# Block products of the first MLP matmul: seven in place of eight, on tiles of twice the tokens

### What does this kernel compute?

```python
def reference(q, k, v, moe_w_ch1, moe_w_ch2, moe2_U, moe2_V, moe2_w_ch1, moe2_w_ch2):
    x = attention(q, k, v)                 # softmax(q k^T / 8), masked by blocks of 64 rows
    x = x.transpose(0, 2, 1, 3).reshape(4, 576, 512)
    # first layer
    u = x + real(fft(fft(x, axis=1), axis=2))
    un = (u - mean(u)) / sqrt(var(u) + 1e-6)        # over the 512 columns
    x = u + maximum(un @ moe_w_ch1, 0) @ moe_w_ch2
    # second layer
    u = x + (x.transpose(0, 2, 1) @ moe2_U @ moe2_V).transpose(0, 2, 1)
    return u + maximum(u @ moe2_w_ch1, 0) @ moe2_w_ch2
```

### What was edited?

A chunk is now six tiles (768 tokens), and slabs are taken in pairs. The product of a pair, W (256 channels x 512) by X (512 x 768 tokens), is cut into 2x2 blocks on each side. Eight block products would give its four result blocks; the new code takes seven (Winograd's form), each of 6 matmuls of 384 columns, from the blocks and from sums of blocks:

- weights, by GpSimd for each pair: S1 = A21 + A22, S2 = S1 - A11, S3 = A11 - A21, S4 = A12 - S2
- input, by GpSimd once for each chunk: T1 = B12 - B11, T2 = B22 - T1, T3 = B22 - B12, T4 = T2 - B21
- results, by VectorE for each pair: C11 = P1 + P2, U2 = P1 + P6, U3 = U2 + P7, C21 = U3 - P4, C22 = U3 + P5, C12 = U2 + P5 + P3

Each product has a PSUM bank out of a ring of four; ScalarE copies P1 out, VectorE adds the others. The order on TensorE is P1 P2 P6 P7 P4 P5 P3. A group is two pairs of products followed by the second product of their four slabs for six tiles, which goes through a ring of three banks and is added to `x_flat` tile by tile in each group. `in_hi` and `in_lo` hold the seven input operands of one chunk and have no second buffer; weights are loaded from HBM again for each chunk, into rings of two. The loops are written out. The mixing of the second layer is spread over the groups of the first chunks.

```diff
-CT = 3
+CT = 6
 CHUNKS = NF // CT
 CN = CT * P
+HN = CN // 2
+KH = KD // 2
+PER_CHUNK = SLABS // 4
+GROUPS = 2 * CHUNKS * PER_CHUNK
+RING = 3
...
-        def pe_f1(pe, n, slab, parity):
...
+        A11, A12, A22, S1, S2, S3, S4 = range(7)
+        B11, B21, B22, T1, T2, T3, T4 = range(7)
+        RING_BANKS = (0, 5, 4, 6)
+        F2_BANK = 1
+        P1, P2, P6, P7, P4, P5, P3 = range(7)
+        def product_bank(q, n):
+            return psum[RING_BANKS[(7 * q + n) % 4]][:, 0:HN]
...
+        def wait_bank_read(pe, q, n):
+            pe.wait_ge((p1_done, c11_done, u2_done, u3_done, c21_done, c22_done, c12_done)[n], q + 1)
+        def pe_product(pe, q, n, a, b):
+            m = 7 * q + n - 4
+            if m >= 0:
+                wait_bank_read(pe, *divmod(m, 7))
+            dst = product_bank(q, n)
+            for kd in range(KH):
+                for w, x in ((w1_hi, in_hi), (w1_hi, in_lo), (w1_lo, in_hi)):
+                    mm = nc.tensor.matmul(dst, w[:, q % 2, a, kd, :], x[:, b, kd, :],
+                                          start=kd == 0 and w is w1_hi and x is in_hi,
+                                          stop=kd == KH - 1 and w is w1_lo)
+            mm.then_inc(product, 1)
+        def pe_pair(pe, q, between):
+            C = q // (2 * PER_CHUNK)
+            fresh = q % (2 * PER_CHUNK) == 0
+            pe.wait_ge(w1_lo_done, 3 * q + 1)
+            if fresh:
+                pe.wait_ge(in_lo_done, 7 * C + B11 + 1)
+            pe_product(pe, q, P1, A11, B11)
+            if fresh:
+                pe.wait_ge(in_lo_done, 7 * C + B21 + 1)
+            if q == 0:
+                pe.wait_ge(u_low_done, NF)
+                pe.wait_ge(odd_copied, NF)
+            pe_product(pe, q, P2, A12, B21)
+            between(0)
+            pe.wait_ge(w1_lo_done, 3 * q + 3)
+            if fresh:
+                pe.wait_ge(in_lo_done, 7 * C + T2 + 1)
+            pe_product(pe, q, P6, S2, T2)
+            if fresh:
+                pe.wait_ge(in_lo_done, 7 * C + T3 + 1)
+            pe_product(pe, q, P7, S3, T3)
+            between(1)
+            if fresh:
+                pe.wait_ge(in_lo_done, 7 * C + T4 + 1)
+            pe_product(pe, q, P4, A22, T4)
+            pe_product(pe, q, P5, S1, T1)
+            between(2)
+            pe_product(pe, q, P3, S4, B22)
+        def act_p1(act, q):
+            wait_product(act, q, P1)
+            if q:
+                act.wait_ge(u2_done, q)
+            nc.scalar.activation(sum_p1[:, :], product_bank(q, P1), ACT.Copy).then_inc(p1_done, 1)
+        def dve_c11(dve, q):
+            dve.wait_ge(p1_done, q + 1)
+            wait_product(dve, q, P2)
+            nc.vector.tensor_tensor(sum_c11[:, :], sum_p1[:, :], product_bank(q, P2), ALU.add).then_inc(c11_done, 1)
+        def dve_u2(dve, q):
+            if q:
+                dve.wait_ge(h_lo_done, 4 * q)
+            wait_product(dve, q, P6)
+            nc.vector.tensor_tensor(sum_u2[:, :], sum_p1[:, :], product_bank(q, P6), ALU.add).then_inc(u2_done, 1)
...
+        def dve_c21(dve, q):
+            dve.wait_ge(u3_done, q + 1)
+            wait_product(dve, q, P4)
+            nc.vector.tensor_tensor(sum_c21[:, :], sum_u3[:, :], product_bank(q, P4), ALU.subtract
+                                    ).then_inc(c21_done, 1)
...
+        def dve_c12(dve, q):
+            dve.wait_ge(u4_done, q + 1)
+            wait_product(dve, q, P3)
+            nc.vector.tensor_tensor(sum_u2[:, :], sum_u2[:, :], product_bank(q, P3), ALU.add).then_inc(c12_done, 1)
...
+        def dve_h_lo(dve, q, n):
+            dve.wait_ge(h_hi_done, 4 * q + n + 1)
+            src, at = hidden(q, n)
+            nc.vector.scalar_tensor_tensor(h_lo[at], src, 0.0, h_hi[at].bitcast(F32), ALU.max, ALU.subtract
+                                           ).then_inc(h_lo_done, 1)
+        def pe_f2(pe, G, i, r):
+            if r == 0 and CT * G + i >= RING:
+                pe.wait_ge(x_added, CT * G + i - RING + 1)
+            pe.wait_ge(w2_lo_done, 4 * G + 2 * r + 2)
+            pe.wait_ge(h_lo_done, 4 * (2 * G + r) + (2 if i < RING else 4))
+            for s in (2 * r, 2 * r + 1):
+                for a, b in ((h_hi, w2_hi), (h_hi, w2_lo), (h_lo, w2_hi)):
+                    m = nc.tensor.matmul(psum[F2_BANK + i % RING][:, :], a[:, s, P * i:P * i + P], b[:, s, :],
+                                         start=s == 0 and a is h_hi and b is w2_hi, stop=s == 3 and a is h_lo)
+            if r:
+                m.then_inc(f2_done, 1)
...
+        def pool_w1_sums(pool, q):
+            pool.wait_ge(w1_in[q % 2], 16 * (q // 2 + 1))
+            if q:
+                pool.wait_ge(w1_lo_done, 3 * q)
+            a = w1_raw[:, q % 2, :, :, :]
+            a11, a12, a21, a22 = (a[:, i, KH * k:KH * k + KH, :] for i in range(2) for k in range(2))
+            s1, s2, s3, s4 = (s_tmp[:, n, :, :] for n in range(4))
+            nc.gpsimd.tensor_tensor(s1, a21, a22, ALU.add).then_inc(s_step, 1)
+            nc.gpsimd.tensor_tensor(s3, a11, a21, ALU.subtract).then_inc(s_step, 1)
+            pool.wait_ge(s_step, 4 * q + 1)
+            nc.gpsimd.tensor_tensor(s2, s1, a11, ALU.subtract).then_inc(s_step, 1)
+            pool.wait_ge(s_step, 4 * q + 3)
+            nc.gpsimd.tensor_tensor(s4, a12, s2, ALU.subtract).then_inc(s_step, 1)
...
+        def act_w1_hi(act, q, n):
+            if n == 0:
+                act.wait_ge(w1_in[q % 2], 16 * (q // 2 + 1))
+                if q > 1:
+                    act.wait_ge(product, 7 * (q - 1))
+            if n == 2:
+                act.wait_ge(s_step, 4 * q + 4)
...
+        def pool_t(pool, C, n):
+            t1, t2 = (t_tmp[:, m, :, :] for m in range(2))
+            dst, a, b = ((t1, block_of_xT(0, 1), block_of_xT(0, 0)), (t2, block_of_xT(1, 1), t1),
+                         (t1, block_of_xT(1, 1), block_of_xT(0, 1)), (t2, t2, block_of_xT(1, 0)))[n]
+            nc.gpsimd.tensor_tensor(dst, a, b, ALU.subtract).then_inc(t_step, 1)
+        def act_in_hi(act, C, n):
+            if n >= T1:
+                act.wait_ge(t_step, 4 * C + n - T1 + 1)
+            else:
+                act.wait_ge(xT_done, CT * C + (CT if n == B22 else RING))
+                if C and n == B11:
+                    act.wait_ge(product, 14 * PER_CHUNK * C)
+            nc.scalar.activation(in_hi[:, n, :, :], in_part(n), ACT.Copy).then_inc(in_hi_done, 1)
...
+                for G in range(GROUPS):
+                    k, g, normed, more = next_tiles(G)
+                    for t in range(4 * G, 4 * G + 2):
+                        pool_w2_lo(pool, t)
+                    q = 2 * G + 2
+                    if q < 2 * GROUPS:
+                        pool_w1_sums(pool, q)
+                    for t in range(4 * G + 2, 4 * G + 4):
+                        pool_w2_lo(pool, t)
+                    if q < 2 * GROUPS:
+                        for n in range(3):
+                            pool_w1_lo(pool, q, n)
+                    if g == PER_CHUNK - 1 and more:
+                        for n in range(4):
+                            pool_t(pool, k // CT, n)
+                    if q < 2 * GROUPS:
+                        pool_w1_sums(pool, q + 1)
+                        for n in range(3):
+                            pool_w1_lo(pool, q + 1, n)
+                    if normed and g == 1:
+                        for n in range(2):
+                            pool_rstd(pool, k // RING + n)
...
+                for n in range(7):
+                    act_in_hi(act, 0, n)
+                for G in range(GROUPS):
+                    k, g, normed, more = next_tiles(G)
+                    later = more and g == PER_CHUNK - 1
+                    q = 2 * G
+                    act_w2_hi(act, 4 * G)
+                    act_p1(act, q)
+                    act_w2_hi(act, 4 * G + 1)
+                    if G == 0:
+                        act.wait_ge(u_high_done, NF)
+                    if later:
+                        act_in_transposed(act, k + RING)
+                        act_in_transposed(act, k + RING + 1)
+                    act_h_hi(act, q, 0)
+                    act_h_hi(act, q, 1)
+                    if later:
+                        act_in_transposed(act, k + RING + 2)
+                    act_h_hi(act, q, 2)
+                    act_h_hi(act, q, 3)
+                    act_p1(act, q + 1)
+                    act_w2_hi(act, 4 * G + 2)
+                    act_w2_hi(act, 4 * G + 3)
+                    if G < GROUPS - 1:
+                        for n in range(3):
+                            act_w1_hi(act, q + 2, n)
+                    for n in range(4):
+                        act_h_hi(act, q + 1, n)
+                    if later:
+                        for n in range(7):
+                            act_in_hi(act, k // CT, n)
+                    if G < GROUPS - 1:
+                        for n in range(3):
+                            act_w1_hi(act, q + 3, n)
...
+                for n in range(7):
```

(198 more changed lines are left out.)

460 lines of the change are left out of this document (173 added, 287 removed).

### What does the profiler show before the change?

The page is one execution under the profiler, slowest core; times in us unless marked ns, Lnnn a source line. Parts: engine busy times, 40 slices in busy tenths (PEclk is TensorE's granted clock), DMA queues, the critical chain, the costliest instruction groups (busy, mean ns, idle before and its releaser), DMA issues.

```text
span 1093.7 us, 17568 instructions
## 1 busy us (share of the span) xinstructions
PE 1075.2 (98%) x6028; PEld 938.8 (86%) x6028; DVE 403.6 (37%) x803; ACT 491.1 (45%) x1086; POOL 665.5 (61%) x591
## 2 busy tenths in 40 slices
PE   5999999999999999999999999999999999999998
PEld 4888888669999989999899995999989999899997
DVE  5899977674223232232322114332121121211211
ACT  5777766223434334443344333444434444344332
POOL 6577896256666666666665652555656556565664
PEclk9999999999999999999999999999999999999999
DMA  7657765361000000000001430000000000000000
GB/s 240 182 182 199 209 197 143 104 231 49 1 1 1 1 1 1 1 0 0 0 0 40 135 118 17 1 1 30 1 1 30 1 29 0 0 29 0 29 1 30
DMA packets 24364, 61.06 MB, mean 56 GB/s; under 512 B 2994, under 2 KB 2996, under 8 KB 24040
## 3 DMA queue, kind: packets, MB, share of 16 engines
q1 hardware_dynamic: 24216, 59.88, 17.7%
q10 hardware_dynamic: 80, 0.29, 0.1%
HBM read 43.65 MB, written 4.72 MB: 44 GB/s over the span
## 4 chain that ended last, share of the span: by engine, by line
PE 91%; POOL 4%; DMA 2%; issue 1%; SPq 1%; DVE 0%; ACT 0%; POOLq 0%; DVEq 0%
PE banks_ps L579 37%; PE banks_ps L593 36%; PE banks_ps L417 3%; PE banks_ps L286 3%; PE banks_ps L1262 3%; PE banks_ps L366 2%; PE banks_ps L1283 2%; PE banks_ps L717 2%; PE banks_ps L608 1%; POOL q_pair L896 1%; DMA fold_rev<-fold_mid 1%; POOL q_pair L891 1%; DMA raw<-kq 1%; PE banks_ps L360 1%; POOL k_high L893 1%
## 5 line engine op out<-in xcount | busy, mean ns | idle before, releaser
L633 POOL TENSOR_TENSOR w_lo<-w_raw,w_hi 128x512 fp32r<-128x512 f32 x192 | 248.8, 1296 | 266.4 <-ACT w_hi L629 266.4
L664 DVE SCALAR_TENSOR_TENSOR h_lo<-banks_ps,h_hi 128x384 fp32r<-128x384 f32 x192 | 107.1, 558 | 545.3 <-ACT h_hi L660 545.3
L642 POOL TENSOR_TENSOR w_lo<-w_raw,w_hi 128x512 fp32r<-128x512 f32 x192 | 247.4, 1288 | 42.3 <-ACT w_hi L638 41.2
L579 PE MATMUL banks_ps<-inT_hi,w_hi 128*128 128x384 f32 x768 | 260.6, 339 | 0.0
L579 PE MATMUL banks_ps<-inT_hi,w_lo 128*128 128x384 f32 x768 | 258.7, 337 | 0.0
L579 PE MATMUL banks_ps<-inT_lo,w_hi 128*128 128x384 f32 x768 | 257.8, 336 | 0.0
L593 PE MATMUL banks_ps<-w_hi,h_lo 128*128 128x512 f32 x576 | 227.8, 396 | 0.0
L593 PE MATMUL banks_ps<-w_lo,h_hi 128*128 128x512 f32 x576 | 227.4, 395 | 0.0
L593 PE MATMUL banks_ps<-w_hi,h_hi 128*128 128x512 f32 x576 | 224.9, 390 | 0.0
L660 ACT ACTIVATE h_hi<-banks_ps 128x384 fp32r<-128x384 f32 x192 | 94.5, 492 | 265.2 <-PE banks_ps L579 265.2
L638 ACT ACTIVATE w_hi<-w_raw 128x512 fp32r<-128x512 f32 x192 | 121.0, 630 | 155.4 <-PE banks_ps L593 155.4
(11 more groups left out here) (118 smaller groups left out, 1073.9 us busy)
## 6 DMA issues: line engine op xcount, KB each, us to landing
raw<-kq SPq DMA_DIRECT2D x32, 576.0 KB, 5.0
v_sb<-v_tiles SPq DMA_DIRECT2D x16, 320.0 KB, 3.6
q_mask<-q_pair SPq DMA_DIRECT2D x32, 144.0 KB, 2.6
w_raw<-w1a SPq DMA_DIRECT2D x16, 256.0 KB, 5.0
x_flat<-x_raw SPq DMA_DIRECT2D x8, 512.0 KB, 6.7
w_raw<-w2a SPq DMA_DIRECT2D x16, 256.0 KB, 6.1
w_raw<-w1b SPq DMA_DIRECT2D x16, 256.0 KB, 2.7
w_raw<-w2b SPq DMA_DIRECT2D x16, 256.0 KB, 3.0
```

Of the source, the lines that this page charges most:

```text
L579: m = nc.tensor.matmul(hid_ps[r][:, 0:CN], a[:, r, kd, :], b[:, parity, kd, :], start=kd == 0 and b is inT_hi and a is w1_hi, stop=kd == K ...
L633: nc.gpsimd.tensor_tensor(w1_lo[:, slab % 2, :, :], w1_raw[:, slab, :, :], w1_hi[:, slab % 2, :, :].bitcast(F32), ALU.subtract).then_inc(w ...
L642: nc.gpsimd.tensor_tensor(w2_lo[:, slab % 2, :], w2_raw[:, slab, :], w2_hi[:, slab % 2, :].bitcast(F32), ALU.subtract).then_inc(w2_lo_done, 1)
L664: nc.vector.scalar_tensor_tensor(h_lo[:, slab % 2, :], hid_ps[slab % 2][:, 0:CN], 0.0, h_hi[:, slab % 2, :].bitcast(F32), ALU.max, ALU.sub ...
```

### How long did it take before?

| | us |
|---|---|
| median of three runs (lowest, highest) | 1097.68 (1097.57, 1098.89) |
| the profiled execution | 1095.52, span 1093.7 |
| TensorE matmuls busy | 1075.2 (98%) |
| GpSimd busy | 665.5 (61%) |
| ScalarE busy | 491.1 (45%) |
| VectorE busy | 403.6 (37%) |

### What happened to the run time?

Run time stayed within half a per cent, down by 0.44%.

| | before | after |
|---|---|---|
| median, us | 1097.52 | 1093.1 |
| profiled execution (span), us | 1095.52 (1093.7) | 1093.89 (1092.0) |
| TensorE matmuls busy, us | 1075.2 | 1046.2 |
| VectorE busy, us | 403.6 | 735.9 |
| GpSimd busy, us | 665.5 | 722.6 |

The ratio of the times is 0.9956, 95% interval 0.994 to 0.9971: faster by 0.4%, where 4% was forecast. Some executions have TensorE at half clock for tens of microseconds in the transform, ahead of the changed code; medians include them, ratios and ranges leave them out.

A forecast was written before the change was run, and what follows sets the result against it. The prediction took TensorE to bound the kernel where the change acts. It summed 1097.7 - 50.4 (matmuls) + 6.5 (start) + 2 (small waits) - 1.4 (end) = 1054.4, predicting 1054 us, range 1048 to 1068.

The forecast's parts named there:

- VectorE's and GpSimd's work hides: Off the path, per pair: GpSimd 9.7 us and VectorE 8.2 us, ScalarE less, hidden behind 15.7 us of TensorE.
- 288 matmuls of 384 columns go, 50.4 us: First product: 7 x 6 matmuls replace 8 x 6 in 48 pairs; at 0.175 us each, 50.4 us less, all on the path.
- A bank has three other products, 3.2 us, to be read in: Block products: each bank can be read during three other products, 3.2 us, so the reading hides.
- The input operands of later chunks hide behind 16.7 us of second product: Chunk borders: preparing the seven operands of later chunks adds no time, covered by 16.7 us of second product.
- 2 us were allowed for all small waits: Chunk borders and mixing: 2 us added on the path for small waits.
- 6.5 us of idle TensorE at the start: Before the first chunk: nothing covers the seven operands; P6 to P4 wait for the T1 to T4 chain, 6.5 us added.
- 1.4 us less at the end: After the last matmul: one addition remains in place of three in 2.05 us, 1.4 us less.
- The way to a slower kernel that had been named: VectorE's additions come late, TensorE idles 1.05 us in each of 48 pairs: about 1114 us; slower by over 0.2%, chance 0.03.

### Why the gain of 43 us came out as 4

The main cause: the step "VectorE's and GpSimd's work hides" failed. The new form puts the sums of the hidden block in SBUF, so h_lo, the rounding rest of that block, has both inputs there, and such a VectorE instruction waits for a GpSimd instruction in flight. h_lo took 1130 and 805 ns where 560 ns were assumed, 185 us in all in place of 107. At the end of a chunk VectorE was late by it, and TensorE stood 2.7 to 2.9 us for a bank of the second product. With three of the four sums of the second pair of each group in PSUM, and with it only the release of their banks changed, the kernel took 1078.2 us in place of 1093.1 (ratios to the kernel before 0.982 and 0.996). These 15 us, of the 39 by which the forecast was missed, are what an experiment shows for this cause.

That it is the place of the operand and not the size or GpSimd's load: with all sums in PSUM every one of 192 h_lo took 550 to 559 ns beside the same instructions of GpSimd, while additions of 384 columns with a PSUM operand took 554 ns in the changed kernel all along. The Trainium skill, SBUF — State Buffer, section "Who interferes with whom", says that a VectorE instruction with two SBUF inputs contends with a GpSimd instruction that reads SBUF, since its second input comes through the shared read interface. The trace agrees: two h_lo took 3.88 us beside GpSimd, and the 60 that met no GpSimd instruction took 546 to 562 ns each.

The short h_lo alone does not give the time back. With all four sums of every pair in PSUM the ratio stayed at 0.995, since TensorE then waited for banks that were held until h_lo. Nor does VectorE's order alone: with the first two additions to `x_flat` moved ahead of the input's low parts the groups at chunk ends fell from 37.4 to 32.9 us, but the kernel still took 1094.1 us, as the next group waited in their place.

Point by point:

- 288 matmuls of 384 columns go, 50.4 us: right in kind, a little large. A group without a wait took 31.58 us against 33.44 for the same work before, 45 us in 24 groups, so this term was 5 us too large. The products took 14.78 us where 14.7 were due and the second product 16.80 where 16.7 were; why was not tested.
- A bank has three other products, 3.2 us, to be read in: right. In groups without other trouble no product waited. It is tight, though: with all sums in PSUM, and banks held until h_lo, each plain group lost 0.9 us.
- The input operands of later chunks hide behind 16.7 us of second product: wrong, and this is the largest miss. 2 us were allowed for all small waits. The five chunk ends lasted 36.0 to 37.5 us where about 32.6, a group without a wait and with its three transposes, was due: 23 us. Of a typical 4.8 us, 2.8 are the wait and most of the rest is the half clock behind it. The groups in which three tiles are transposed from the normalised input lost another 5 us, and the two groups with the first mixing products 5. With sums of the second pair in PSUM the chunk ends took 12 us less in all, the transposing groups 3 and the first mixing group 2; the rest was not tested.
- 6.5 us of idle TensorE at the start, for the chain of the operands T1 to T4 through GpSimd, ScalarE and VectorE: the chain was the right one, its length was not. The first product began 7.1 us later than `pe_f1` before, and the first group took 7.8 us more than one without a wait: 15 us, of which 1.3 are transposes that moved there. GpSimd's sums took 2.5 us where 1.9 were estimated and a low part 1.7 where 1.0 was, since the two take turns, and behind the idle time the clock was granted at 0.50: 21 matmuls began 0.32 us behind the one before in place of 0.175. Leaving the first chunk's T1 to T4 out brought 5 us.
- 1.4 us less at the end, as one addition is left there in place of three: right.

The sum, in the traces: -45 for the matmuls, -1 at the end, +14 at the start, +23 at the chunk ends and +10 in transposing and mixing groups make +1; the spans differ by -1.7 us, so some 3 us are not accounted for.

The way to a slower kernel that had been named, additions late by one product in all 48 pairs, is not what happened: the waits were few and lay at the borders. The largest error in the working was that the cost of VectorE's operations was scaled from rows whose operand was in PSUM to operations whose operand was not. It is not the only one: with this and the start mended in part the time is 1071.9 us, still above the 1068 at which the range ended.

What stays open: how much of the 15 us lost at the start the lower clock costs by itself, and the 0.2 us a group in the pace of the matmuls. An estimate for the clock, from the changed kernel's trace: behind the last wait of the start ten matmuls followed at 0.32 us in place of 0.175, about 1.5 us; ahead of it TensorE waited for operands anyway. A form without any two-SBUF operation beside GpSimd (the low parts of the input too) was not tried. Removing both known causes in part, with sums of the second pair in PSUM and no T1 to T4 in the first chunk, gave 1071.9 us, where the 45 us alone would give 1052; in that profile each chunk end still has a wait of 1.6 to 1.7 us, and the first product still begins 5 us later than before. At a chunk end with the sums of the second pair in PSUM three low parts of the input, which also have both inputs in SBUF, took 4.67 us beside GpSimd; in the changed kernel they took 2.68 us with GpSimd idle.

### What carries over to other kernels?

- When a change turns a PSUM operand of VectorE into an SBUF one, price the instruction again: if its other operand is in SBUF too, add what is left of the GpSimd instruction that it meets. Here 558 ns became 805 and 1130 on average.
- Busy shares of 60 to 70% on two such engines are not slack when their instructions exclude each other. Look at the chunk border, where their work piles up, and not at the mean of a group.
- A wait removed by reordering comes back if a second chain ends just behind it. Moving two additions forward took 4.5 us from a border and gave 3.9 us back in the next group, half of it through ScalarE's order; holding all PSUM banks longer gave 0.9 us back in every plain group. What worked was to hold banks only where nothing wants them, which brought 15 us.

### What did the runs show of the hardware?

- An idle stretch of TensorE of 2.75 us ahead of the first product was followed by a granted clock of 0.50 for about 13 us, in which more idle time fell; one of 2.86 us at a chunk end by 0.57 over 4 us. It does not always fall: of the five waits of 2.7 to 2.9 us at chunk ends in the changed kernel four were followed by the lower level. The five of 1.6 to 1.7 us with sums of the second pair in PSUM left the clock at 1.00, while two of the five of 1.8 to 2.0 us for ScalarE's copy, with two additions moved forward, did not. So a wait of nearly 3 us cost more than itself in most cases, and one of 2 us in some.
- GpSimd pays as well: a sum of 768 columns (`t_tmp`) took 1.81 us beside VectorE instructions with a PSUM operand and up to 2.54 us beside in_lo, whose inputs are both in SBUF.
